# Second channel product with channels on partitions and its last 64 channels folded by one matmul, in a fused attention and mixer kernel

## The chip, the cores and the metric

One core of one Trainium2 chip runs the whole program. The metric is the device time of one execution in microseconds (us); lower is better.

## What is computed

The reference is a chain of three blocks on two batches of 768 tokens. The first, a gated linear attention with 8 heads of 40 channels, gives `x` with 320 channels. The change is in the second block and in the way its result reaches the third:

```python
def _moe_ref(x, w_tok1, w_tok2, w_ch1, w_ch2):
    xt = x.transpose(0, 2, 1)
    h = np.maximum(xt @ w_tok1, 0.0) @ w_tok2
    u = x + h.transpose(0, 2, 1)
    h2 = np.maximum(u @ w_ch1, 0.0) @ w_ch2      # 320 -> 1536 -> 320
    return (u + h2)                              # called x2 below

def _moe2_ref(x, w_val, conv_w, w_out):          # x is x2
    # gate_pre: causal convolution over 5 tokens, channel by channel
    gate = 1.0 / (1.0 + np.exp(-gate_pre))
    return (gate * (x @ w_val)) @ w_out
```

## The kernel before

The program is written by hand for each engine, in the order of its queue; semaphores join the engines. Precision comes from splitting: an fp32 value is held as a high part, rounded to the fp32r type that TensorE (PE) takes in a short pass, and a low part, the rest. A product of split operands is three matmuls (high by high, high by low, low by high). The 320 channels are kept as three groups of 128. The third group holds the last 64 channels twice, on partitions 0 to 63 and 64 to 127, so that a weight tile with its high part above and its low part below (`ch1_st`, `val_st`, `out_st`) needs two matmuls in place of three.

The 1536 tokens of both batches are worked off in four quarters (`q` = 0 to 3) of `T` = 384 tokens, three tiles of 128. For a quarter, 13 steps (`i`) follow each other. In step `i` the PE makes 128 of the 1536 hidden channels (`channel_hidden`, 8 matmuls of 384 columns, line 1172), which go to one of two banks, `shared0` and `shared1`, in turn. ScalarE (ACT) takes the high part with a relu (`h_hi`, line 824) and VectorE (DVE) the low part (`h_lo`, line 1104). Two steps later `channel_out` (line 1306) multiplies them with the second weights and adds into three banks `h2_ps`, one for each tile of tokens. There the hidden values are the stationary operand and the weights `ch2_hi`, `ch2_lo` with their 320 columns are streamed: 3 tiles by 3 matmuls of 320 columns for each of 12 hidden blocks.

So `h2` comes out with tokens on partitions, while `u`, `x2` and the third block have channels there. At a quarter's end ACT and DVE copy the banks to `h2` (`take_h2`, lines 726, 727, 1015, 1016), and the PE transposes each tile in three 128 by 128 pieces (`turn`, line 1318), into a shared bank. DVE adds `u`, which POOL (GpSimd) has put into `x2` (`residual`, line 630), in `x2_tile` (line 1023). ACT then makes the high part (`x2_high`, line 735) and DVE the low one (`x2_low`, line 1027). The table `TURN_AT` puts the transposes of quarters 0 and 2 into steps 2 and 3 of the next quarter; those of quarter 1 stand between the token products (`token_hidden`, line 1244) of the second batch. In the steps of the next quarter the convolution (DVE, lines 1038 and 1039), the value product (`value`) and the output product (`project`) of a quarter are done.

The last quarter has no next one, and its work stands alone at the end, called the tail here. The PE does three output products of quarter 2 with the transposes of quarter 3 between them, then the value product (line 1427) into three banks of its own, then the output product (lines 1436 to 1441). DVE adds the three tiles, and then does ten operations (taps) of the convolution for channel groups 0 and 1, with one low part between them. POOL makes the low parts of the other two tiles (line 651) and adds the taps of group 2 (line 660), which ACT has multiplied (line 847). The gated product (line 1055) comes after the last tap on DVE.

A list of jobs (`shared_bank_jobs`) gives the order in which the two shared banks are used; job `n` has bank `n % 2`, and `begin` makes the PE wait until job `n - 2` has been read.

Of the kernel before, what the change touches and what calls it, by code (L numbers as in the profile page):

```python
# [35 lines left out]
F32 = mybir.dt.float32  # L36
F32R = mybir.dt.float32r
# [27 lines left out]
TURN_AT = {2: (0, 1), 3: (2,)}  # L65
# [20 lines left out]
def shared_bank_jobs():  # L86
# [10 lines left out]
    for q in range(NQ):  # L97
        if q % 2 == 0:
            if q > 0:
                jobs += [("x2", q - 1, t) for t in range(TT)]  # L100
            jobs += [("u", q + k, d) for k in range(2) for d in range(3)]
        for i in range(STEPS):
# [4 lines left out]
            if q % 2 == 1 and i in TURN_AT:  # L107
                jobs += [("x2", q - 1, t) for t in TURN_AT[i]]
# [8 lines left out]
def build(nc, qT, kT, kn, vn, on, fg, ig, tok1, tok2, ch1, ch2, val, wout, conv, ident, mask, out):  # L117
# [5 lines left out]
    with ctx:  # L123
# [20 lines left out]
        ch2_hi = sb("ch2_hi", [P, FT, DM], F32R)  # L144
        ch2_lo = sb("ch2_lo", [P, FT, DM], F32R)
# [11 lines left out]
        x2 = sb("x2", [P, 3, KW - 1 + T], at=stage_at)  # L157
# [6 lines left out]
        h2 = sb("h2", [P, TT, DX])  # L164
        ht = sb("ht", [64 + D1, HG * L], at=gates_at + 4 * 4 * 3 * T)
# [48 lines left out]
        conv_sb = sb("conv_sb", [P, 3, KW])  # L214
        ident_f = ident_r[:].bitcast(F32)
# [39 lines left out]
        conv_in = sem("conv_in")  # L255
        stage_in = [sem(f"stage_in{k}") for k in range(2)]
# [153 lines left out]
        def _(sp):  # L410
# [75 lines left out]
            for u in range(2, NU):  # L486
# [3 lines left out]
                if u == 5:  # L490
                    sp.dma_start(conv_sb[:], conv).then_inc(conv_in, 16)
            for n in range(NQ * TT):
# [10 lines left out]
        def hi_lo_of(p):  # L503
# [9 lines left out]
            if name == "ch2":  # L513
                def flat(t):
                    return t[:, 4 * n:4 * n + 4, :].rearrange("p c d -> p (c d)")
                return [(raw[:, 0:4 * DM], flat(ch2_hi), flat(ch2_lo))], None
# [7 lines left out]
        def make_lo(eng, p, which="both"):  # L524
# [15 lines left out]
            if which in (0, 1):  # L540
# [9 lines left out]
        def _(pool):  # L550
# [62 lines left out]
            def residual(q):  # L613

                if q == 0:
                    pool.wait_ge(split[8], 2)
                else:
# [26 lines left out]
            for q in range(NQ):  # L644
                residual(q)
# [3 lines left out]
            for t in range(TT - 1):  # L649
                pool.wait_ge(x2_hi_ready, TT * q + t + 1)  # L650
                pool.tensor_tensor(x2_lo[:, :, tile_cols(t)], x2[:, :, KW - 1 + t * P:KW - 1 + (t + 1) * P],
# [830 lines left out]
```

## Time and profile before

| what | value |
|---|---|
| median of 3 runs | 288.86 us (288.39 to 289.34) |
| the profiled execution | 291.4 us |
| its span, first to last instruction | 289.3 us |
| mean granted TensorE clock | 0.994 of full speed |
| busy: PE, PE weight loads | 91%, 85% |
| busy: DVE, ACT, POOL | 62%, 40%, 30% |

Busy times overlap: the PE's matmuls are pipelined, and the end of one is modelled, so the distance from the start of one to the start of the next is the price of a matmul in a stream, and its duration is not. A row of the timeline gives the start, the duration, the engine, the line and the operation; equal neighbours are merged, with their number as `x6`. A full fp32 matmul is recorded as two instructions, and an fp32r one or a transpose as one.

### The profile page before, as it was taken

The page shows a single profiled execution, that of the slowest core. Times are in us where ns is not written, and L with a number is a line of the kernel's source. Part 1 is how long each engine was busy: PE and PEld are TensorE (multiplying, and loading weights), DVE is VectorE, ACT ScalarE, POOL GpSimd, SP SyncE. Part 2 cuts the span into 40 slices and gives each one's busy share as a digit, 9 for nine tenths or more (in the row PEclk, how much of TensorE's full clock was granted, in tenths as well). Part 3 has the DMA queues.
Part 4 walks back from the last instruction along what each step waited for, and adds up shares of the span by engine and source line. Part 5 has one row for each costly group of instructions (what it writes and reads, how often), then busy time and mean ns, then how long its engine had stood idle before and what let it go on. Part 6 is the DMA issues. An engine that isn't in the chain of part 4 may idle for free.

```text
span 289.3 us, 5204 instructions
## 1 busy us (share of the span) xinstructions
PE 264.7 (91%) x1964; PEld 247.3 (85%) x1964; DVE 180.0 (62%) x401; ACT 115.4 (40%) x212; POOL 85.7 (30%) x102
## 2 busy tenths in 40 slices
PE   0598788999999999999999999999999999999675
PEld 0587677679799999999999997899999999999564
DVE  7988877486878568535866303537653168742991
ACT  2664545488444432443432223322232332232731
POOL 4415578903654553155004000000040000130710
PEclk9999999999999999999999999999999999999988
DMA  7699987664765143220000010000000100000101
GB/s 219 155 274 321 302 265 219 212 198 124 208 189 132 57 142 91 84 68 3 0 0 2 3 66 2 0 0 2 0 2 23 45 1 2 0 2 0 56 13 68
DMA packets 26289, 25.68 MB, mean 89 GB/s; under 512 B 13977, under 2 KB 22009, under 8 KB 26265
## 3 DMA queue, kind: packets, MB, share of 16 engines
q1 hardware_dynamic: 21976, 18.72, 22.2%
q10 hardware_dynamic: 4288, 6.64, 7.1%
q8 instruction: 15, 0.25, 0.4%
q14 instruction: 10, 0.07, 0.1%
HBM read 23.34 MB, written 2.02 MB: 88 GB/s over the span
## 4 chain that ended last, share of the span: by engine, by line
PE 74%; DVE 7%; issue 7%; POOL 5%; ACT 4%; DMA 1%; SPq 0%; ACTq 0%; POOLq 0%; DVEq 0%
PE shared L1172 30%; PE h_ps L1306 22%; PE s_ps L1210 4%; PE hv_ps L1191 2%; PE s_ps L1244 2%; PE hv_ps L1195 2%; DVE gate L1039 2%; PE shared L1271 2%; PE h_ps L1244 2%; POOL qs L597 2%; PE shared L1221 1%; DMA mask_sb<-mask 1%; PE shared L1318 1%; DVE prob L930 1%; PE shared L1256 1%
## 5 line engine op out<-in xcount | busy, mean ns | idle before, releaser
L1104 DVE SCALAR_TENSOR_TENSOR h_lo<-shared,h_hi 128x384 fp32r<-128x384 f32 x48 | 26.5, 557 | 40.2 <-ACT h_hi L824 40.1
L1306 PE MATMUL h_ps<-ch_hi,h_hi 128*128 128x320 f32 x144 | 45.4, 315 | 0.0
L1306 PE MATMUL h_ps<-ch_hi,h_lo 128*128 128x320 f32 x144 | 44.5, 309 | 0.0
L824 ACT ACTIVATE h_hi<-shared 128x384 fp32r<-128x384 f32 x48 | 23.1, 488 | 53.2 <-PE shared L1172 50.1
L1306 PE MATMUL h_ps<-ch_lo,h_hi 128*128 128x320 f32 x144 | 44.3, 308 | 0.0
L1172 PE MATMUL shared<-u_hi,ch_hi 128*128 128x384 f32 x96 | 33.1, 344 | 0.1
L1172 PE MATMUL shared<-u_lo,ch_hi 128*128 128x384 f32 x96 | 32.6, 339 | 0.0
L1172 PE MATMUL shared<-u_hi,ch_lo 128*128 128x384 f32 x96 | 32.5, 339 | 0.0
L1210 PE MATMUL s_ps<-q_in,k_in 128*128 128x128 f32 x192 | 27.1, 300 | 3.9 <-DMA q_in<-qT 3.9
L1210 PEld LDWEIGHTS s_ps<-q_in,k_in 128*128 128x128 f32 x192 | 25.2, 211 | 6.1 <-DMA q_in<-qT 4.5
L1039 DVE SCALAR_TENSOR_TENSOR gate<-x,conv_sb,gate 128x384 f32<-128x384 f32 x44 | 29.0, 668 | 1.0
L1306 PEld LDWEIGHTS h_ps<-ch_hi,h_hi 128*128 128x128 f32 x144 | 27.1, 188 | 0.4 <-issue 0.2
L1306 PEld LDWEIGHTS h_ps<-ch_lo,h_hi 128*128 128x128 f32 x144 | 27.1, 188 | 0.0
L1306 PEld LDWEIGHTS h_ps<-ch_hi,h_lo 128*128 128x128 f32 x144 | 27.0, 188 | 0.0
L702 ACT ACTIVATE prob<-prob 128x512 f32<-128x512 f32 x24 | 14.8, 628 | 26.0 <-DVE prob L930 25.9
L942 DVE TENSOR_TENSOR prob<-s_ps,prob 128x512 f32<-128x512 f32 x24 | 16.4, 689 | 13.0 <-PE s_ps L1210 11.9
L543 POOL TENSOR_TENSOR ch_lo<-stage,ch_hi 128x640 fp32r<-128x640 f32 (+1 forms) x10 | 16.6, 1668 | 14.6 <-ACT ch_hi L673 11.8
L1195 PE MATMUL hv_ps<-prob,v_in 128*41 128x128 f32 x192 | 18.9, 285 | 0.5 <-DVE prob L942 0.5
L1172 PEld LDWEIGHTS shared<-u_hi,ch_hi 128*128 128x128 f32 x96 | 18.0, 188 | 1.2 <-DVE state L955 0.5
L1191 PE MATMUL hv_ps<-qs,apart 128*41 128x128 f32 x160 | 16.1, 276 | 2.2 <-POOL qs L597 1.7
L1172 PEld LDWEIGHTS shared<-u_hi,ch_lo 128*128 128x128 f32 x96 | 18.0, 188 | 0.0
L1172 PEld LDWEIGHTS shared<-u_lo,ch_hi 128*128 128x128 f32 x96 | 18.0, 188 | 0.0
(181 smaller groups left out, 550.3 us busy)
## 6 DMA issues: line engine op xcount, KB each, us to landing
G_all<-G_scratch SPq DMA_DIRECT2D x11, 512.0 KB, 5.8
o_sig<-on ACTq DMA_DIRECT2D x2, 960.0 KB, 6.7
k_in<-kT SPq DMA_DIRECT2D x24, 80.0 KB
q_in<-qT SPq DMA_DIRECT2D x24, 80.0 KB
kn_in<-kn SPq DMA_DIRECT2D x12, 160.0 KB, 4.3
v_in<-vn SPq DMA_DIRECT2D x12, 160.0 KB, 4.8
stage<-ch ACTq DMA_DIRECT2D x3, 640.0 KB, 4.3
out<-o_sb SPq DMA_DIRECT2D x12, 160.0 KB, 1.8
```

The costliest lines, as they stand in the source:

```text
L543: eng.tensor_tensor(lo[:, half], raw[:, half], hi[:, half].bitcast(F32), ALU.subtract).then_inc(split[p], 1)
L702: act.activation(prob[w % 4][:], prob[w % 4][:], ACT.Exp).then_inc(exp_ready, 1)
L824: act.activation(h_hi[i % 3][:], ps_of(key)[:, 0:T], ACT.Relu).then_inc(hi_ready, 1)
L942: dve.tensor_tensor(prob[w % 4][:], s_ps[g][:], prob[w % 4][:], ALU.mult).then_inc(prob_ready, 1)
L1039: return dve.scalar_tensor_tensor(out=gate[:, d, :], in0=xt, scalar=w, in1=gate[:, d, :], op0=ALU.mult, op1=ALU.add)
L1104: took(dve.scalar_tensor_tensor(out=h_lo[i % 3][:], in0=ps_of(key)[:, 0:T], scalar=0.0, in1=h_hi[i % 3][:].bitcast(F32), op0=ALU.max, op1= ...
L1172: last = pe.matmul(out_ap, w, x, start=(n == 0), stop=(n == len(terms) - 1))
L1191: pe.matmul(hv_ps[64 * g:64 * g + D1, tile_cols(j)], apart[v % 2][:, g, j * D1:(j + 1) * D1], qs[v % 2][:, tile_cols(j)], start=True, stop ...
L1195: last = pe.matmul(hv_ps[64 * g:64 * g + D1, tile_cols(j)], v_in[v % 3][:, g * HG + j, :], prob[(2 * v + g) % 4][:, tile_cols(j)], start=( ...
L1210: last = pe.matmul(s_ps[g][:, tile_cols(j)], k_in[k_buffer(u)][:, g, tile_cols(j)], q_in[k][:, tile_cols(j)], start=True, stop=True)
L1244: last = pe.matmul(tok_ps[b][e][:, 0:DM], tok1_sb[:, w], y[:, c, 0:DM], start=(c == 0), stop=(c == NC - 1))
L1306: last = pe.matmul(h2_ps[t][:, 0:DM], a[:, tile_cols(t)], w[:, f, :], start=(f == 0 and n == 0), stop=(f == FT - 1 and n == 2))
```

## The change

`channel_out` now has the weights stationary and streams the hidden values: 384 tokens are the columns, and channels come out on partitions. Channel groups 0 and 1 take three matmuls each for a hidden block. The last 64 channels have their high and low weights side by side as the 128 columns of one stationary tile, `ch2_rest`, which takes two matmuls (by `h_hi`, by `h_lo`): partitions 0 to 63 of its bank hold the product with the high weights and 64 to 127 that with the low ones. A step so has 8 matmuls of 384 columns, where it had 9 of 320. ACT copies that bank to `halves`, and `fold` multiplies it with a 0/1 matrix `twice` in one full fp32 matmul, which adds the halves and gives the sum on both. Transposes and `h2` go. `x2_sum` adds group 0 and 1 from their banks to `x2`, and group 2 from the fold's bank. `x2_high` and `x2_low` go by channel group and not by tile. The fold of quarters 0 and 2 is in step 1 of the next, and the residual of quarter 0, for which `x2` now has memory of its own, moves to step 8 of quarter 0 on POOL. In the tail the three low parts are all POOL's, and the value product takes all high parts of `x2` before the low ones.

```diff
-TURN_AT = {2: (0, 1), 3: (2,)}
+FOLD_AT = 1
+X2_HI_AT = {1: (0, 1), 2: (2,)}
+X2_LO_AT = {1: 0, 2: 1, 3: 2}
+RESIDUAL_AT = 8
...
-    return jobs + ([("out", NQ - 2, 0)] + [("x2", NQ - 1, t) for t in range(TT)]
-                   + [("out", NQ - 2, t) for t in range(1, TT)])
+    return jobs + [("fold", NQ - 1)] + [("out", NQ - 2, t) for t in range(TT)]
...
-            for t in range(TT - 1):
-                pool.wait_ge(x2_hi_ready, TT * q + t + 1)
+            for c in range(3):
+                pool.wait_ge(x2_hi_ready, 3 * q + c + 1)
...
-            def take_h2(q, t):
-                act.wait_ge(h2_full, TT * q + t + 1)
+            def take_halves(q):
+                act.wait_ge(h2_full, 3 * q + 1)
                 if q > 0:
-                    full(act, ("x2", q - 1, t))
-                act.activation(h2[:, t, 0:DM], h2_ps[t][:, 0:DM], ACT.Copy)
-                act.activation(h2[:, t, DM:DX], h2_ps[t][:, 2 * P:DM], ACT.Copy).then_inc(h2_out[t], 1)
+                    full(act, ("fold", q - 1))
+                act.activation(halves[:], h2_ps[2][:, 0:T], ACT.Copy).then_inc(h2_out[2], 1)
...
+            def x2_sum(q, d):
+                xt = x2[:, d, KW - 1:KW - 1 + T]
                 dve.wait_ge(x2_base, 3 * (q + 1))
+                if d == 2:
+                    key = ("fold", q)
+                    full(dve, key)
+                    took(dve.tensor_tensor(xt, ps_of(key)[:, 0:T], xt, ALU.add), key)
+                else:
+                    dve.wait_ge(h2_full, 3 * q + 2 + d)
+                    dve.tensor_tensor(xt, h2_ps[d][:, 0:T], xt, ALU.add).then_inc(h2_out[d], 1)
...
-                        terms = [(hi, ch2_hi), (hi, ch2_lo), (lo, ch2_hi)]
-                        for n, (a, w) in enumerate(terms):
-                            last = pe.matmul(h2_ps[t][:, 0:DM], a[:, tile_cols(t)], w[:, f, :],
+                for f in fs:
+                    for n, a in enumerate((h_hi[f % 3], h_lo[f % 3])):
+                        last = pe.matmul(h2_ps[2][:, 0:T], ch2_rest[:, f, :], a[:],
+                                         start=(f == 0 and n == 0), stop=(f == FT - 1 and n == 1))
...
+                        terms = [(ch2_hi, hi), (ch2_lo, hi), (ch2_hi, lo)]
+                        for n, (w, a) in enumerate(terms):
+                            last = pe.matmul(h2_ps[d][:, 0:T], w[:, f, tile_cols(d)], a[:],
...
-            def turn(q, t):
-                ps = begin(("x2", q, t))
-                pe.wait_ge(h2_out[t], q + 1)
-                for d in range(3):
-                    last = pe.transpose(ps[:, tile_cols(d)], h2[:, t, tile_cols(d)], ident_f[:, :])
+            def fold(q):
+                ps = begin(("fold", q))
+                pe.wait_ge(h2_out[2], q + 1)
+                pe.matmul(ps[:, 0:T], twice_sb[:], halves[:], start=True, stop=True).then_inc(shared_full, 1)
```

How it moves the queues, in two places. On the PE in quarters 1 and 3 the new rows between the hidden block of step 1 and that of step 2 are (`u_hi`, `ch_hi` are its operands, `halves` and `twice_sb` the fold's):

```order
L1176 MATMUL shared<-u_hi_70,ch_hi 128x384 [waits shared_done1]
...
L1176 MATMUL shared<-u_lo_72,ch_st 128x384
L1331 MATMUL shared<-halves,twice_sb 128x384 [waits twice_in,h2_out2,shared_done0]
L1176 MATMUL shared<-u_hi_70,ch_hi 128x384 [waits shared_done1]
...
L1307 MATMUL h_ps<-h_hi_82,ch_rest 128x384 [waits h2_out2,shared_done0]
```

The fold is a job in the rotation, so step 2's block has the bank of step 1's and waits for its reading (`shared_done1`); before, nothing stood between the blocks and step 2's had the bank of step 0's.

On DVE in the tail the rows were these (`x` is `x2`, `gate` the convolution's sum):

```order
L1023 TENSOR_TENSOR x_65<-shared,x_65 128x3x128 [waits x2_base,shared_full] x3
L1038 TENSOR_SCALAR gate<-x_65,conv_sb 128x384 [waits gv_lo_ready,gv_hi_ready,conv_in,shared_done1]
L1038 TENSOR_SCALAR gate<-x_65,conv_sb 128x384 [waits gv_hi_ready,gv_lo_ready,conv_in]
L1039 SCALAR_TENSOR_TENSOR gate<-x_65,conv_sb,gate 128x384 [waits vector_step]
L1027 TENSOR_TENSOR x_lo<-x_65,x_hi 128x3x128 [waits x2_hi_ready]
L1039 SCALAR_TENSOR_TENSOR gate<-x_65,conv_sb,gate 128x384 [waits vector_step] x7
L1055 TENSOR_TENSOR gate<-s_ps,gate 128x384 [waits gate_ready,last_full] x2
```

and with the change they are:

```order
L1030 TENSOR_TENSOR x_66<-h_ps,x_66 128x384 [waits h2_full,x2_base] x2
L1027 TENSOR_TENSOR x_66<-shared,x_66 128x384 [waits shared_full,x2_base]
L1045 TENSOR_SCALAR gate<-x_66,conv_sb 128x384 [waits gv_lo_ready,gv_hi_ready,conv_in,shared_done0]
L1045 TENSOR_SCALAR gate<-x_66,conv_sb 128x384 [waits gv_hi_ready,gv_lo_ready,conv_in]
L1046 SCALAR_TENSOR_TENSOR gate<-x_66,conv_sb,gate 128x384 [waits vector_step] x8
L1062 TENSOR_TENSOR gate<-s_ps,gate 128x384 [waits gate_ready,last_full] x2
```

The first two sums no longer wait for the PE's shared bank, and the low part has left the row of taps.

## Rows read from the trace of the kernel before

**Rows 1.** The page: busy times, and the granted clock in 40 slices.
```profile
PE 264.7 (91%) x1964; PEld 247.3 (85%) x1964; DVE 180.0 (62%) x401; ACT 115.4 (40%) x212; POOL 85.7 (30%) x102
...
PEclk9999999999999999999999999999999999999988
```
**Rows 2.** Busy us (instructions) in stretches: PE, weight loads, DVE, ACT, POOL; clock, DMA, GB/s.
```profile
228.20:266.20 38.00, 38.00 (x238) 37.62 (x238) 21.92 (x41) 11.40 (x25) 3.47 (x4) 1.00 0.00 1
266.20:289.30 23.10, 15.08 (x83) 13.61 (x81) 14.76 (x21) 9.42 (x21) 6.52 (x6) 0.93 0.12 43
```
**Rows 3.** Groups by form: count, busy us, mean ns, then idle time before them.
```profile
L1306 PE MATMUL h_ps<-ch_lo,h_hi 128*128 128x320 f32 x144 | 44.3, 308 | 0.0
...
L1306 PEld LDWEIGHTS h_ps<-ch_lo,h_hi 128*128 128x128 f32 x144 | 27.1, 188 | 0.0
...
L1244 PE MATMUL s_ps<-y,tok_sb 128*128 128x320 f32 x24 | 7.1, 433 | 0.0
```
**Rows 4.** Timeline of the PE in quarter 2: channel_out, hidden and value blocks follow.
```profile
205.62 0.31 PE L1306 MATMUL h_ps<-ch_hi,h_hi 128*128 128x320 f32 x1
...
206.93 0.34 PE L1172 MATMUL shared<-u_hi,ch_hi 128*128 128x384 f32 x1
...
208.35 0.33 PE L1172 MATMUL shared<-x_hi,val_hi 128*128 128x384 f32 x1
...
209.74 0.31 PE L1306 MATMUL h_ps<-ch_hi,h_hi 128*128 128x320 f32 x1
```
**Rows 5.** Timeline around the transposes of quarter 0 (two rows) and of quarter 1.
```profile
133.88 0.49 PE L1318 MATMUL shared<-ident_r,h 128*128 128x128 f32 x3
134.12 0.39 PE L1306 MATMUL h_ps<-ch_hi,h_hi 128*128 128x320 f32 x1
...
171.02 3.39 PE L1244 MATMUL s_ps<-y,tok_sb 128*128 128x320 f32 x12
174.25 0.49 PE L1318 MATMUL shared<-ident_r,h 128*128 128x128 f32 x3
174.58 1.24 PE L1244 MATMUL s_ps<-y,tok_sb 128*128 128x320 f32 x4
```
**Rows 6.** Timeline of quarter 1: hidden blocks of steps 1 and 2, reading of step 0's.
```profile
131.01 0.33 PE L1172 MATMUL shared<-u_hi,ch_hi 128*128 128x384 f32 x1
...
131.74 0.56 DVE L1104 SCALAR_TENSOR_TENSOR h_lo<-shared,h_hi 128x384 fp32r<-128x384 f32 x1 [1.28 <-ACT h_hi L824]
...
132.40 0.39 PE L1172 MATMUL shared<-u_hi,ch_hi 128*128 128x384 f32 x1
```
**Rows 7.** Timeline of quarter 0: DVE's exponents in step 8, the residual's new place.
```profile
112.32 3.91 DVE L930 SCALAR_TENSOR_TENSOR prob<-G_all,A_col,mask_sb 128x128 f32<-128x128 f32 x8
```
**Rows 8.** Timeline of the tail, PE and DVE.
```profile
266.23 0.31 PE L1172 MATMUL shared<-out_hi,gv_hi 128*128 128x320 f32 x1
...
268.68 1.02 DVE L1023 TENSOR_TENSOR x<-shared,x 128x384 f32<-128x384 f32 x2 [0.19 <-PE shared L1318]
...
269.74 1.78 DVE L1038 TENSOR_SCALAR gate<-x,conv_sb 128x384 f32<-128x384 f32 x2
...
279.39 0.55 DVE L1055 TENSOR_TENSOR gate<-s_ps,gate 128x384 f32<-128x384 f32 x1
...
280.55 0.63 PE L1436 MATMUL h_ps<-out_hi,gv_hi 128*128 128x320 f32 x1 [1.92 <-ACT gv_hi L749]
```
**Rows 9.** Groups of the tail: three taps and a low part while POOL works, five taps after it; POOL's own.
```profile
L1039 DVE SCALAR_TENSOR_TENSOR gate<-x,conv_sb,gate 128x384 f32<-128x384 f32 x3 | 4.1, 1386 | 0.0
...
L1027 DVE TENSOR_TENSOR x_lo<-x,x_hi 128x384 fp32r<-128x384 f32 x1 | 1.3, 1342 | 0.0
...
L1039 DVE SCALAR_TENSOR_TENSOR gate<-x,conv_sb,gate 128x384 f32<-128x384 f32 x5 | 2.8, 607 | 0.0
...
L660 POOL TENSOR_TENSOR gate<-gate,taps 128x384 f32<-128x384 f32 x3 | 3.4, 1137 | 0.4
L651 POOL TENSOR_TENSOR x_lo<-x,x_hi 128x384 fp32r<-128x384 f32 x2 | 2.1, 1074 | 13.3 <-PE shared L1318 13.3
```

More of the change, by code:

```diff
@@ L99, in shared_bank_jobs @@
             if q > 0:
-                jobs += [("x2", q - 1, t) for t in range(TT)]
+                jobs.append(("fold", q - 1))
             jobs += [("u", q + k, d) for k in range(2) for d in range(3)]
@@ L106, in shared_bank_jobs @@
                 jobs += attention(1, ATT_AT[i])
-            if q % 2 == 1 and i in TURN_AT:
-                jobs += [("x2", q - 1, t) for t in TURN_AT[i]]
+            if q % 2 == 1 and i == FOLD_AT:
+                jobs.append(("fold", q - 1))
             if q > 0 and i in VAL_AT:
@@ L539, in make_lo @@
                                   ALU.subtract).then_inc(split[p], 2 if alone else 1)
-            if which in (0, 1):
+            if which in (0, 1) and len(pairs) == 2:
+                raw, hi, lo = pairs[which]
+                eng.tensor_tensor(lo, raw, hi.bitcast(F32), ALU.subtract).then_inc(split[p], 1)
+            elif which in (0, 1):
                 (raw, hi, lo), = pairs
@@ L643, in _ @@
                     attention(1, ATT_AT[i])
-            for q in range(NQ):
+                if i == RESIDUAL_AT:
+                    residual(0)
+            for q in range(1, NQ):
                 residual(q)
@@ L788, in _ @@
                     if q > 0:
-                        for t in range(TT):
-                            x2_high(q - 1, t)
+                        for d in range(3):
+                            x2_high(q - 1, d)
                         hidden_a(q // 2)
@@ L826, in _ @@
                         attention(1, ATT_AT[i])
-                    if q % 2 == 1 and i in TURN_AT:
-                        for t in TURN_AT[i]:
-                            x2_high(q - 1, t)
+                    if q % 2 == 1 and i in X2_HI_AT:
+                        for d in X2_HI_AT[i]:
+                            x2_high(q - 1, d)
                     if q > 0 and i in SIG_AT:
@@ L836, in _ @@
                             output(q - 1, t)
-                take_h2(q, 0)
-                take_h2(q, 2)
+                take_halves(q)
             q = NQ - 1
+            for d in range(3):
+                x2_high(q, d)
             output(q - 1, 0)
-            for t in range(TT):
-                x2_high(q, t)
             act.wait_ge(conv_in, 16)
@@ L1079, in _ @@
                     if q > 0:
-                        for t in range(TT):
-                            x2_tile(q - 1, t)
+                        x2_sum(q - 1, 2)
                         hidden_a(q // 2)
@@ L1118, in _ @@
                         gated_low(q - 1, VAL_AT[i])
-                take_h2(q, 1)
+                x2_sum(q, 0)
+                x2_sum(q, 1)
             q = NQ - 1
-            for t in range(TT):
-                x2_tile(q, t)
-            done(dve, ("x2", q, TT - 1))
+            x2_sum(q, 2)
+            done(dve, ("fold", q))
             step = [None, None]
@@ L1392, in _ @@
                             turn_y(1, ATT_AT[i])
-                    if q % 2 == 1 and i in TURN_AT:
-                        turn(q - 1, TURN_AT[i][0])
+                    if q % 2 == 1 and i == FOLD_AT:
+                        fold(q - 1)
                     if q > 0 and i in VAL_AT:
@@ L1403, in _ @@
                         channel_out(q, (FT - 2, FT - 1))
-                    if q % 2 == 1 and i in TURN_AT:
-                        for t in TURN_AT[i][1:]:
-                            turn(q - 1, t)
                     if q == 0 and i in ATT_AT and ATT_AT[i] == NC:
```

115 lines of the change are left out of this document (55 added, 60 removed).

## The prediction

> **What bounds the kernel now.** I read the page first: the PE is busy 91% of the span, at full clock until the last slices [rows 1]. Busy time by stretches comes next, and the reader is to see two regimes. In quarter 3 the PE is busy all 38.0 of 38.0 us, so there a change of the PE's work is a change of the time. In the tail it is busy 15.1 of 23.1 us, and the mean clock is 0.93 [rows 2]: some other chain sets the end. Then come the prices. Since matmuls are pipelined, I take them from starts on the timeline and not from the 308 ns of a group.
>
> The tail's chain is on DVE. Let E be the end of the last channel_out, where the output product starts, 266.23. The third sum ends at 269.70, that is E + 3.47; the ten taps and a low part follow without a break, and the first gated product starts at 279.39, or E + 13.16 [rows 8]. The PE stands idle 1.92 us before its last product, waiting for the chain behind it [rows 8]. After E + 13.16 nothing is changed.
>
> The sum is made against the profiled execution's 291.4 us, 2.5 above the median of the runs; I put its differences on the median, 288.86.
>
> **1. channel_out: +3.8 us.** A block of 9 matmuls of 320 columns takes 206.93 - 205.62 = 1.31 us, 146 ns each. The block now has 8 of 384 columns. Two neighbours show blocks of just that shape: the value product takes 209.74 - 208.35 = 1.39 us (174 ns each), the hidden block before it 208.35 - 206.93 = 1.42 [rows 4]. I take 1.39, since the value block shares with the new one that nothing waits in it. That is +0.08 us a block, and there are 48, in stretches where the PE has no idle time: +3.8. With 1.42 it would be +5.3, the upper bound; the lower is 3.4, since the starts are rounded to 0.01, and below it is nothing but a cheaper matmul than any row shows. The change drops a matmul, but it adds columns: 3072 in place of 2880.
>
> A rule speaks for another outcome. The Trainium skill (Perfetto Trace Analysis, Identifying the Most-Contended Engine) says that for TensorE the busy share of the weight loads, and not that of the matmuls, tells how near it is to its limit. Read as the price, the loads would give 48 fewer of 188 ns, a gain of 9 us. The trace does not agree: starts 146 ns apart are closer than one load's 188 ns [rows 3, 4], so loads overlap, and the spacing follows the columns.
>
> **2. Transposes out, folds in, outside the tail: +0.5 us.** In quarters 1 and 3 three groups of transposes go, each 0.24 us, and the matmul behind a group starts late, which its 0.39 us against 0.31 shows [rows 5]; with 0.08 for that, 0.96 per quarter. The fold is new. Full fp32 with 320 columns costs 3.23 us for 12 records, 0.269 each, 171.02 to 174.25, and two records are one matmul [rows 3, 5]. For 384 columns I scale: 2 x 0.323 = 0.65 us. Bounds: 0.54, the price at 320 columns, and 0.8, with half a weight load exposed.
>
> The fold also brings a wait. Step 0's block ends at 131.01, and its low part is read out at 131.74 + 0.56 = 132.30; the PE takes the bank again at 132.40 [rows 6]. So a bank comes back 1.39 us after its block. Before, a block of 1.39 us lay between, and nothing was lost. Now step 2's block needs the bank of step 1's, and between them lies only the fold: it starts 1.39 us after step 1's end, of which 0.65 is the fold and 0.74 a stall. Queued behind it on the PE is all of the quarter. Per quarter +1.39 - 0.96 = +0.43; for two, +0.9. At the third place, between quarters 1 and 2, three groups of 0.33 go (174.25 to 174.58 [rows 5]) and one fold comes, with token products for cover: -0.3. Together +0.5, from 0 to +1.2.
>
> **3. POOL's residual of quarter 0 moved to step 8: +0.3.** Three POOL additions, about 1.1 us each for this shape [rows 9], now run where DVE makes 8 exponents in 3.91 us [rows 7]. In the tail, DVE operations with two SBUF operands next to POOL take 1.39 us and alone 0.61 [rows 9], so I expect DVE to come up to 2 us late there. The next hidden block's parts wait behind the exponents on ACT and DVE, but the PE has the attention and score matmuls of that step before it needs them. I take +0.3, between 0 and +1.0. At its old place POOL worked under full PE time, so nothing is gained.
>
> **4. Hidden blocks: -0.5.** The one behind a 320-column block took 1.42 us, but one behind another 384-column block 1.39 (131.01 to 132.40) [rows 4, 6]. With 384 columns everywhere the 0.03 might vanish for some 44 blocks. No row tells the reason, so I take less than half, between 0 and -1.3.
>
> **5. The tail: -2.4 us.** Group 0's sum can start before E, since its bank is complete 6 matmuls earlier. Group 1's runs from about E + 0.2 to 0.8. The fold runs on the PE from E to E + 0.65, with `halves` copied while the last 12 matmuls ran, and the third sum (0.55 us) ends at E + 1.4. So the taps start at E + 1.5 and not 3.5. Their own price changes too. The low part, 1.34 us on DVE, is gone from between them; but POOL has it now, seven operations in place of six. POOL starts at about E + 0.35, when the first high part is there: three low parts of 1.07 and four additions of 1.14 with small gaps end at E + 8.6 [rows 9]. While POOL works, DVE's taps come one per 1.3 us. The first two take 1.78 together [rows 8], to E + 3.3; then 4 in the 5.3 us to E + 8.6, and the last 4 start 0.55 apart alone: E + 10.8, against 13.16. That is -2.4. If the low part's 1.34 and the 2.0 were both gained in full, and 0.4 of contention with them, it would be -3.7; if the taps were all slow, -1.4. The PE is no bound here: fold 0.65, output products 24 x 0.146, value product 24 x 0.173, in all E + 8.3.
>
> The PE then is idle about 3.5 us before the last product, where it was 1.92. In the trace the clock fell to 1.2 GHz at that place, for about 3.2 us by the mean of 0.93 [rows 2]. I count no difference; a drop that doesn't come would give 1.6 us, one that lasts through the product would cost 0.8.
>
> **At nothing:** the copies of `h2` that go (ACT and DVE had idle time beside the PE in every quarter), the other split of the second weights on POOL and ACT (the same elements, and due several steps later), the 64 KB load of `twice`, and the order of the last value product. If DVE lost its slack, the sums of 0.55 us would show at a quarter's end; there the next hidden block, 1.39 us, covers them.
>
> **Sum:** 3.8 + 0.5 + 0.3 - 0.5 - 2.4 = +1.7 us: 293.1 for the profiled execution, 290.6 on the median.
>
> **The rivals.**
> A, *the tail gives back more than the stream costs* (ends faster). Its place is DVE's row of taps. For it: sums straight from PSUM, and no low part among the taps. If POOL holds DVE up less than in rows 9, the tail gives 3.7, and with a chain that much shorter and no clock drop 1.6 more: 3.8 + 0.5 + 0.3 - 0.5 - 5.3 = -1.2, 287.7. It decides from a tail gain of 5.0 on. Against it: POOL gets one operation more, and the idle time before the last product grows, so the clock has more cause to fall.
> B, *a matmul has one price, whatever its columns* (ends faster). At 146 ns for all, 48 fewer are -7.0 us in place of +3.8: 279.8. The value block's 174 ns speak against it. By the Trainium skill's rule on loads (above) the time would come out on this side as well.
> C, *the terms cancel*: stream +3.4, hidden blocks -1.3, tail -3.0, the rest +0.8: 288.8. Each is inside its bounds, but all have to lean one way.
> D, *new waits in the rotation*: 1.42 us a block (+5.3), the fold's stalls at +1.2, the exponents late by 1.0, no gain in hidden blocks, a tail of -2.0: +5.5, 294.4. It decides once the PE shows idle time in steps 1 to 3 or behind step 8.
> That the change does not do what it says is hardly a case: the order of the queues shows 8 matmuls a block and one fold.
>
> **How the numbers follow.** About 0.3%, 0.87 us, is what a measurement here can tell from no change. Forecast (+0.9 to +4.0) 0.47; A 0.20; B 0.03; C 0.18; D 0.12. Slower is 0.47 + 0.12 = 0.59, within 0.18, faster 0.23. The range leaves out B and the outer halves of A and D, and reaches from 287.2 to 293.6; it holds cases of both signs. The likeliest case's own range is 289.8 to 292.9.
>
> **What would show it.** In the profile after: a channel_out block from start to start at 1.39 us (right), or 1.31 and less (part 1 wrong); one fold of about 0.65 us as two records, and a PE stall of 0.7 us behind it in quarters 1 and 3 alone; hidden blocks at 1.39 or 1.42; PE idle behind step 8 of quarter 0 below 1 us; in the tail the first gated product near E + 10.8, and taps of 1.3 us beside POOL. The prediction is wrong above all if the PE's stream is shorter than before, or if the tail gives over 5.0 us.

## The result and the profile after

| | before | after |
|---|---|---|
| median, lowest to highest, us | 288.62 (288.04 to 289.34, 4 runs) | 295.98 (294.87 to 298.05, 4 runs) |
| ratio, after to before, 95% interval | | 1.026 (1.019 to 1.033) |
| profiled execution, us; its span | 291.4; 289.3 | 294.87; 293.1 |
| PE, weight loads, DVE, ACT, POOL busy | 91, 85, 62, 40, 30% | 91, 85, 62, 38, 30% |

Slower, as forecast, but by 7 us and not by 1.7: the time lies above the whole range. The four executions had spans of 293.1 to 296.2 us, so the profiled one is the fastest of them, while that of before, at 291.4, was slower than its own median by 2.5. An execution more than 1.5% above the fastest of its kernel is left out of the ratios; that is one of four in e4 below (296.81 us) and none elsewhere.

The page of the kernel after, busy times and the granted clock, answers [rows 1]:

```profile
PE 266.0 (91%) x1888; PEld 248.5 (85%) x1888; DVE 181.5 (62%) x392; ACT 112.7 (38%) x203; POOL 87.4 (30%) x103
...
PEclk9959999999989999999999999999999999999998
```

The PE has 76 records less and is busy 1.3 us more. The clock now has two dips that before did not have, near 15 and 80 us; the first costs nothing, since quarter 0 starts at 66.78 us and started at 67.00. Stretches of the kernel after, with the columns of [rows 2] (here steps 0 to 2 of quarter 0, quarter 2, and the tail):

```profile
66.78:83.02 16.24, 14.30 (x118) 13.14 (x118) 12.99 (x29) 8.02 (x15) 8.97 (x8) 0.90 0.70 194
...
191.90:232.99 41.09, 41.09 (x242) 40.98 (x241) 19.25 (x35) 11.00 (x23) 3.39 (x4) 1.00 0.04 13
...
272.00:293.10 21.10, 13.80 (x75) 12.95 (x74) 14.21 (x19) 8.86 (x19) 7.87 (x7) 0.92 0.14 48
```

**Where the time went.** I cut both executions at the same instructions of the PE (starts on the timeline), and did the same for a second profiled execution of each kernel (experiments e1 and e2 below). Lengths in us:

| stretch | before | before again | after | after again | again, after less before |
|---|---|---|---|---|---|
| up to quarter 0 | 67.00 | 66.13 | 66.78 | 66.64 | +0.51 |
| quarter 0, steps 0 to 2 | 13.39 | 13.38 | 16.24 | 14.30 | +0.92 |
| steps 3 to 7 | 23.90 | 23.89 | 24.09 | 24.15 | +0.26 |
| steps 8 to 12 | 25.31 | 25.31 | 26.44 | 26.50 | +1.19 |
| quarter 1 with the token products | 58.04 | 58.07 | 58.35 | 58.48 | +0.41 |
| quarter 2 | 40.52 | 40.47 | 41.09 | 41.08 | +0.61 |
| quarter 3, to E | 38.07 | 38.05 | 39.01 | 39.00 | +0.95 |
| E to the first gated product | 13.16 | 13.14 | 11.11 | 11.11 | -2.03 |
| from there to the end | 9.93 | 8.40 | 9.96 | 9.98 | +1.58 |

From quarter 0 on, where no wait changes, a stretch repeats to 0.13 us or less, and the table can be read as a bill. Three things stand out. Quarter 0 loses 4.2 us in the first pair, 2.9 of it in its first three steps, and 2.4 in the second, 0.9 there and 1.2 in steps 8 to 12. The tail gives 2.0 of the forecast 2.4. And the last stretch, which I took as unchanged, is 9.9 to 10.0 us in three executions and 8.4 in one: [rows 8] came from an execution of before in which the clock fell in the last product, and it does not do so in the second.

**The stream is as forecast.** Quarter 2 of the kernel after, a hidden block, a channel_out block and the next hidden block:

```profile
205.91 0.34 PE L1176 MATMUL shared<-u_hi,ch_hi 128*128 128x384 f32 x1
...
207.29 0.34 PE L1307 MATMUL h_ps<-h_hi,ch_rest 128*128 128x384 f32 x1
...
208.68 0.34 PE L1176 MATMUL shared<-u_hi,ch_hi 128*128 128x384 f32 x1
```

channel_out takes 1.39 us, and the hidden block ahead 1.38: the 0.03 that it had lost behind the old channel_out block [rows 4] is gone. The pair takes 2.77, where it took 2.73.

**The wait in steps 0 to 2.** Kernel after, timeline of POOL and DVE in step 0, then of the PE two products later (the brackets hold the idle time before, and what ended it):

```profile
71.95 0.73 POOL L548 TENSOR_TENSOR ch_rest<-stage,ch_rest 128x256 fp32r<-128x256 f32 x1
...
72.48 4.81 DVE L939 SCALAR_TENSOR_TENSOR prob<-G_all,A_col,mask_sb 128x128 f32<-128x128 f32 x8
...
72.64 2.44 POOL L548 TENSOR_TENSOR ch_lo<-stage,ch_hi 128x1024 fp32r<-128x1024 f32 x1
...
77.86 0.85 ACT L834 ACTIVATE h_hi<-shared 128x384 fp32r<-128x384 f32 x2
78.37 1.02 DVE L1110 SCALAR_TENSOR_TENSOR h_lo<-shared,h_hi 128x384 fp32r<-128x384 f32 x2 [1.07 <-ACT h_hi L834]
...
78.98 0.76 PE L1225 MATMUL shared<-wv,kn_in 128*64 128x41 f32 x16 [1.72 <-DVE h_lo L1110]
```

The same place before:

```profile
69.74 4.65 POOL L543 TENSOR_TENSOR ch_lo<-stage,ch_hi 128x640 fp32r<-128x640 f32 x3 [11.54 <-ACT ch_hi L673]
...
72.61 3.50 DVE L930 SCALAR_TENSOR_TENSOR prob<-G_all,A_col,mask_sb 128x128 f32<-128x128 f32 x8
...
77.80 0.64 PEld L1221 LDWEIGHTS shared<-wv,kn_in 128*64 128x64 f32 x16 [0.59 <-DVE h_lo L1104]
77.80 0.76 PE L1221 MATMUL shared<-wv,kn_in 128*64 128x41 f32 x16 [0.40 <-DVE h_lo L1104]
```

The second weights come in pieces, and for each piece POOL makes the low part in two operations. They were two halves of 640 columns. With the new layout they are 1024 columns (groups 0 and 1) and 256 (`ch2_rest`): the same elements, in one long operation and a short one, and in this step it is the long one. DVE's exponents, 8 operations of 0.34 us in their median, run beside it. How long the longest of them lasts can be read from the line view of the exponents of this step; first before, then after:

```profile
L930 DVE SCALAR_TENSOR_TENSOR prob<-G_all,A_col,mask_sb x8: 337/338/1654, 72.6 to 75.8; 128x128 f32<-128x128 f32 x8
```

```profile
L939 DVE SCALAR_TENSOR_TENSOR prob<-G_all,A_col,mask_sb x8: 337/340/2468, 72.5 to 76.5; 128x128 f32<-128x128 f32 x8
```

(ns, shortest, median and longest.) One exponent takes 2.47 us beside POOL's 2.44; before, one took 1.65 beside POOL's third operation. The Trainium skill (SBUF — State Buffer, Who interferes with whom) says that a DVE instruction with two SBUF inputs contends with a GpSimd instruction that reads SBUF, through an interface that both share. The traces agree: the 0.34 us become 2.47. The exponents end later, the hidden values behind them on ACT and DVE too, and the PE waits 1.72 us in place of 0.40. In this execution the clock then fell to 1.2 GHz from 79.7 us, for 3.4 us, which the 0.90 of the first stretch above shows; in the second (e2) the wait was 1.23 and the clock stayed full. Of the 1.94 us between the two, 1.44 is more busy time of the PE (14.30 against 12.86 us) and 0.5 more waiting.

**The tail.** Kernel after, from the fold on:

```profile
272.00 0.81 PE L1331 MATMUL shared<-halves,twice_sb 128*128 128x384 f32 x2
...
272.48 3.10 POOL L660 TENSOR_TENSOR x_lo<-x,x_hi 128x384 fp32r<-128x384 f32 x3 [11.08 <-ACT x_hi L746]
...
272.91 0.56 DVE L1027 TENSOR_TENSOR x<-shared,x 128x384 f32<-128x384 f32 x1
...
273.51 2.30 DVE L1045 TENSOR_SCALAR gate<-x,conv_sb 128x384 f32<-128x384 f32 x2
...
275.72 7.47 DVE L1046 SCALAR_TENSOR_TENSOR gate<-x,conv_sb,gate 128x384 f32<-128x384 f32 x8
...
277.36 3.71 POOL L669 TENSOR_TENSOR gate<-gate,taps 128x384 f32<-128x384 f32 x3
...
283.11 0.55 DVE L1062 TENSOR_TENSOR gate<-s_ps,gate 128x384 f32<-128x384 f32 x1
...
284.27 0.44 PE L1443 MATMUL h_ps<-out_hi,gv_hi 128*128 128x320 f32 x1 [3.79 <-ACT gv_hi L759]
```

E is 272.00, the taps start at E + 1.5, as forecast, and the gated product at E + 11.1, forecast 10.8. POOL's seven operations end at E + 9.1 and not 8.6, which fits the 0.3 us. The first two taps, 1.78 us in [rows 8], take 2.30 here, with POOL's third low part beside them (e11 takes it away).

### The profile page after: what moved, and what is told of

Same layout as the page of the kernel before. It is cut to its first block, busy times and chain, and to the rows that moved or that the text cites. A ratio compares the mean times of both kernels' runs of the same rounds, so it can differ in the third digit from the quotient of the medians.

```text
span 293.1 us, 5022 instructions
## 1 busy us (share of the span) xinstructions
PE 266.0 (91%) x1888; PEld 248.5 (85%) x1888; DVE 181.5 (62%) x392; ACT 112.7 (38%) x203; POOL 87.4 (30%) x103
## 4 chain that ended last, share of the span: by engine, by line
PE 70%; DVE 10%; issue 6%; POOL 4%; ACT 4%; DMA 3%; SPq 0%; ACTq 0%; POOLq 0%; DVEq 0%
PE shared L1176 27%; PE h_ps L1318 16%; PE h_ps L1307 5%; PE s_ps L1214 4%; DVE prob L939 4%; DVE gate L1046 2%; PE h_ps L1248 2%; PE s_ps L1248 2%; PE hv_ps L1195 2%; PE shared L1275 2%; PE hv_ps L1199 2%; PE shared L1225 2%; DMA mask_sb<-mask 1%; DMA stage<-val 1%; POOL qs L606 1%
## 5 line engine op out<-in xcount | busy, mean ns | idle before, releaser
L1318 PE MATMUL h_ps<-h_lo,ch_hi 128*128 128x384 f32 x96 | 32.6, 340 | 0.0
L1318 PE MATMUL h_ps<-h_hi,ch_hi 128*128 128x384 f32 x96 | 32.6, 340 | 0.0
L1318 PE MATMUL h_ps<-h_hi,ch_lo 128*128 128x384 f32 x96 | 32.6, 340 | 0.0
L1046 DVE SCALAR_TENSOR_TENSOR gate<-x,conv_sb,gate 128x384 f32<-128x384 f32 x44 | 29.6, 681 | 1.0
L951 DVE TENSOR_TENSOR prob<-s_ps,prob 128x512 f32<-128x512 f32 x24 | 16.3, 689 | 10.8 <-PE s_ps L1214 9.5
L939 DVE SCALAR_TENSOR_TENSOR prob<-G_all,A_col,mask_sb 128x128 f32<-128x128 f32 x40 | 20.4, 579 | 0.0
L1318 PEld LDWEIGHTS h_ps<-h_hi,ch_hi 128*128 128x128 f32 x96 | 18.3, 191 | 0.0
L1318 PEld LDWEIGHTS h_ps<-h_hi,ch_lo 128*128 128x128 f32 x96 | 18.3, 191 | 0.0
L1318 PEld LDWEIGHTS h_ps<-h_lo,ch_hi 128*128 128x128 f32 x96 | 18.3, 191 | 0.0
```

Source lines behind the costliest of these rows:

```text
L939: last = dve.scalar_tensor_tensor(out=prob[(2 * u + g) % 4][:, tile_cols(j)], in0=G_all[u % 2][:, tile_cols(h)], scalar=A_col[:, col:col + ...
L951: dve.tensor_tensor(prob[w % 4][:], s_ps[g][:], prob[w % 4][:], ALU.mult).then_inc(prob_ready, 1)
L1046: return dve.scalar_tensor_tensor(out=gate[:, d, :], in0=xt, scalar=w, in1=gate[:, d, :], op0=ALU.mult, op1=ALU.add)
L1318: last = pe.matmul(h2_ps[d][:, 0:T], w[:, f, tile_cols(d)], a[:], start=(f == 0 and n == 0), stop=(f == FT - 1 and n == 2))
```

## The experiments

All kernels ran beside runs of the kernel before on the same chip; ratios are to these, with the 95% interval; they are not the quotients of the medians to the last digit. e1 to e4 ran on one chip, e5 to e8 on a second, e9 to e11 on a third, with medians of the kernel before of 289.33, 288.63 and 289.08 us, so a difference of medians between these groups holds the chips' difference too, and the ratios are the fairer measure there. My theory after the result was that three things had been missed or sized wrong: POOL's long operation beside the exponents, the clock in the last product, and the residual. The rival was that the stream itself is dearer than its spacing shows, and the differences in quarter 0 are scatter.

### e1, e2: both kernels again, unchanged

> The kernel before, unchanged, for a second profile. Its profiled execution on record took 291.4 us, 2.5 more than its median. Theory 1 (the trace on record is typical, the runs just differ by a constant outside the program): the new profile has a span within 0.5 us of 289.3. Theory 2 (the execution on record was slow inside the program): the new span is 286 to 287.5 us, and the 2 to 3 us are missing at one place in the first 70 us or between steps 0 and 3 of quarter 0, with a clock or a load wait there.

> The changed kernel, unchanged, for a second profile and more runs. It ran between 294.9 and 298.1 us. If the clock in quarter 0 is what scatters, spans and mean clocks go together, and the PE falls to half clock at a place behind a stall of about 2 us in steps 0 to 2 of quarter 0. Median expected 295 to 297 us.

Before again: 288.87 us (10 runs), ratio 0.999 (0.997 to 1.001), span 286.8. After again: 293.47 us (4 runs, 292.99 to 296.81), ratio 1.017 (1.011 to 1.024), span 291.2. So the change costs 5 us here by its ratio (4.1 by the medians) and cost 7 in the first comparison, with intervals that just overlap. Theory 2 of e1 held for the size and not for the place: of the 2.5 us, 0.9 lie ahead of quarter 0, 1.5 in the last stretch, and nothing in steps 0 to 3. The expectation for e2 missed: its median is below 295, the wait in quarter 0 was 1.23 us, and the clock did not fall there. The second pair of traces is the bill above. The last product in e1, then in e2 (columns of [rows 2]):

```profile
279.60:283.10 3.50, 3.50 (x24) 3.50 (x24) 2.10 (x5) 1.30 (x3) 0.00 (x0) 1.00 0.00 0
```

```profile
282.40:287.50 5.10, 5.08 (x24) 5.07 (x24) 2.12 (x5) 1.33 (x4) 0.00 (x0) 0.67 0.00 0
```

The same 24 matmuls take 3.5 us at full clock and 5.1 with most of it at 1.2 GHz.

### e3: the small part of a piece first

```diff
-              (1, 0): (5, 0), (1, 1): (5, 1), (1, 2): (6, 0), (1, 3): (6, 1),
+              (1, 0): (5, 1), (1, 1): (5, 0), (1, 2): (6, 1), (1, 3): (6, 0),
```

POOL makes the 256 columns in the step of the exponents, and the 1024 one step later.

> The changed kernel, with the two unequal low parts of the second weights (1024 and 256 columns) in the other order on POOL for pieces 5 and 6: the small one comes in the attention step where the large one was. Theory A (POOL's 2.4 us operation beside DVE's exponents makes the PE wait 1.9 us and lets the clock fall for 3.4 us): the exponents of step 0 take 3.5 us or less in place of 4.8, the PE stall before step 1's block falls from 1.9 to 0.6 us or less, the full clock stays, and the time falls by 2.5 to 3.5 us against the changed kernel. Rival B (the stall comes from ACT's later load and high part): no change, within 0.5 us.

291.97 us (5 runs), ratio 1.008 (1.005 to 1.012). Exponents and PE in step 0:

```profile
71.11 1.47 POOL L548 TENSOR_TENSOR ch_rest<-stage,ch_rest 128x256 fp32r<-128x256 f32 x2
71.63 2.67 DVE L939 SCALAR_TENSOR_TENSOR prob<-G_all,A_col,mask_sb 128x128 f32<-128x128 f32 x8
...
76.42 0.64 PEld L1225 LDWEIGHTS shared<-wv,kn_in 128*64 128x64 f32 x16 [0.19 <-issue]
```

The 8 exponents take 2.67 us, no wait on DVE is left, and steps 0 to 2 take 12.99 us, against 14.30 in e2 and 13.38 in e1. The same elements, by the same engine, in another place: 1.3 us. The other traces bear it out. The five with the long operation beside these exponents (after, e2, e4, e5, e6) take 14.30 to 16.24 us for steps 0 to 2, the five with the short one (e3, e8 to e11) 12.92 to 13.12, and the three of the kernel before (before, e1, e7) 13.37 to 13.39. So 1.3 us is the least that it costs, and the cause is shown; the rival falls for it. The fall of the whole time, forecast at 2.5 to 3.5 us, is 1.5 by the medians and 2.6 by the ratios; the clock stayed full in quarter 0, as expected, but in this execution it fell 0.9 us ahead of the last product, which lost 1.1 us more than in e2.

### e4: the residual in step 10 instead of 8

`RESIDUAL_AT = 10`, nothing else.

> The changed kernel with the residual of quarter 0 in step 10 and not in step 8 on POOL. Theory: beside DVE's exponents it makes them take 6.2 in place of 3.9 us and costs the PE 0.4 to 0.8 us in steps 8 to 11; in step 10 there are no exponents, so 0.3 to 1.0 us less than the changed kernel. Rival: in step 10 it delays POOL's gate products, and the gain is nothing or up to 0.5 us of loss.

293.36 us (4 runs), ratio 1.013 (1.009 to 1.017). Exponents of step 8, in the kernel after and in e4:

```profile
115.11 6.17 DVE L939 SCALAR_TENSOR_TENSOR prob<-G_all,A_col,mask_sb 128x128 f32<-128x128 f32 x8
```

```profile
113.82 3.97 DVE L939 SCALAR_TENSOR_TENSOR prob<-G_all,A_col,mask_sb 128x128 f32<-128x128 f32 x8
```

Steps 8 to 12 take 25.67 us, against 26.50 in e2: the residual costs 0.83 in step 8. The median alone could not show it (293.36 against 293.47). This trace loses 0.5 us more than e2's in steps 0 to 2, and 1.0 in the tail, with 6.8 us at half clock. The stretch shows it.

### e5: the fold in step 2

`FOLD_AT = 2`, `X2_HI_AT = {1: (0, 1), 3: (2,)}`: behind the hidden block of step 2 and not between those of steps 1 and 2.

> The changed kernel with the fold of quarters 0 and 2 in step 2 of the next quarter, where the first channel_out block stands behind it, and not in step 1. Theory: the fold's 0.65 us alone does not cover the 1.4 us in which step 1's bank comes back, so a stall of 0.7 us goes in each of quarters 1 and 3, and the time falls by 1.4 us. Rival: the stall only moves to the next hidden block, gain below 0.3 us.

292.04 us (4 runs), ratio 1.012 (1.006 to 1.019). The stall in quarter 1 of the kernel after, then e5 at its fold:

```profile
136.46 0.81 PE L1331 MATMUL shared<-halves,twice_sb 128*128 128x384 f32 x2
...
137.79 0.44 PE L1176 MATMUL shared<-u_hi,ch_hi 128*128 128x384 f32 x1 [0.53 <-DVE h_lo L1110]
```

```profile
138.75 0.84 PE L1331 MATMUL shared<-halves,twice_sb 128*128 128x384 f32 x2
139.13 0.63 PE L1307 MATMUL h_ps<-h_hi,ch_rest 128*128 128x384 f32 x1
```

From the fold's start to the next block were 1.33 us, 0.65 of it the fold; in e5 nothing waits. Quarter 3 falls from 39.00 to 38.27 us, and quarter 1 up to the tokens from 42.64 to 41.81. The stall was 0.7 to 0.8 us in each of two quarters, as worked out from [rows 6]. This execution had a fall of the clock at 80.8 us, as the one of after, so its span of 293.3 says less than those stretches.

### e6, e7: the PE kept busy ahead of the last product

Twenty matmuls of 384 columns (8 in e7, in the kernel before) that write a bank that nobody reads stand on the PE between the value product and the wait for the gate.

```diff
+            done(pe, ("out", q - 1, 1))
+            for n in range(WARM):
+                pe.matmul(ps_of(("out", q - 1, 1))[:, 0:T], val_st[:, 0:P], x2_hi[:, 2, :], start=True, stop=True)
             for d in range(3):
```

> The changed kernel with 20 matmuls of 384 columns (3.5 us) added to the PE's idle 3.9 us before the last output product; they write a shared bank that nothing reads any more, so the output is unchanged. Theory (the idle time lets the clock fall to 1.2 GHz for the last product): full clock to the end, the last product takes 3.5 in place of 5.0 to 6.2 us, and the time falls by 1.5 to 2.7 us although the PE does more. Rival: the clock has other reasons or the last product waits for the vector and scalar engines anyway, within 0.4 us.

> The kernel before with 8 such matmuls (1.4 us) in its 1.9 us of idle time before the last product. In one of its two profiles the clock was full there and the span 2.5 us shorter (1.6 of it there), in the other it was half. Theory: the executions agree better, and the median falls by 0.5 to 1.2 us. Rival: no change within 0.3 us.

After with it: 293.15 us (4 runs), ratio 1.014 (1.007 to 1.020). Before with it: 288.57 us (10 runs), ratio 0.998 (0.995 to 1.002). The last product of e6, then of e7:

```profile
284.00:287.60 3.60, 3.51 (x24) 3.52 (x24) 2.19 (x5) 1.39 (x4) 0.00 (x0) 1.00 0.00 0
```

```profile
279.60:283.10 3.50, 3.48 (x24) 3.48 (x24) 2.12 (x5) 1.32 (x3) 0.00 (x0) 1.00 0.02 5
```

It runs at full clock in both. In the kernel before this gains nothing in the median. In the kernel after the trace has the 1.6 us, but the median is only 0.3 us below e2's, and the ratio 0.4% (1.1 us), within the intervals. The trace of e6 lost 1.5 us against e2's in quarter 0, 0.5 in steps 0 to 2 and 1.0 in steps 3 to 7, where more of POOL's work met the next exponents:

```profile
92.04 2.40 POOL L549 TENSOR_TENSOR ch_lo<-stage,ch_hi 128x1024 fp32r<-128x1024 f32 x1 [4.73 <-ACT ch_rest L683]
...
95.86 0.81 POOL L586 TENSOR_TENSOR wv<-v_in,w_col 128x328 f32<-128x328 f32 x1 [0.20 <-DMA v_in<-vn]
...
97.10 1.27 POOL L607 TENSOR_TENSOR qs<-q_in,decay 128x512 f32<-128x512 f32 x1
```

```profile
92.76 6.97 DVE L940 SCALAR_TENSOR_TENSOR prob<-G_all,A_col,mask_sb 128x128 f32<-128x128 f32 x8
```

In the profiled execution after, the long operation began at 92.61 us and the exponents only at 93.97, 1.36 us behind it and not 0.72, and they took 3.72. The next step's work on POOL (the last two rows above) there began at 98.17, after the exponents; in e6 it began in their midst. So where POOL's work falls against DVE's shifted by 0.6 to 1.1 us between executions of the same program up to there, and each shift became a wait. e6 alone decided little, and e8 and e9 put the question again.

### e8, e9: all mended, with the busy PE and without

e8 is the kernel after with the edits of e3, e4, e5 and e6; e9 has `WARM = 0`.

> The changed kernel with all four: the small low part first, the residual in step 10, the fold in step 2, the PE kept busy before the last product. If the causes are separate, their gains add to 1.5 + 0.4 + 1.4 + 1.9, about 5 us less than the changed kernel's 293.5, so 288 to 289 us, level with the kernel before or up to 1 us below it. Rival: the gains overlap or one brings a new wait, 290 to 291 us.

> The mended kernel of e8 without the 20 added matmuls, that is with the small low part first, the residual in step 10 and the fold in step 2. Theory: without them the clock falls in the 3.9 us of idle time, and the last product takes 5.0 to 6.2 and not 3.5 us, so the median is 1.5 to 2.5 us above e8's 287.1: 288.6 to 289.6. Rival (the clock plays no part in the median, as e7 gave no gain): within 0.4 us of e8.

e8: 287.12 us (12 runs, 285.71 to 287.62), ratio 0.994 (0.991 to 0.997), span 285.2. e9: 289.21 us (12 runs, 287.68 to 291.85), ratio 1.001 (0.998 to 1.003), span 287.4. The last product in each, with the idle time before it:

```profile
277.98 0.41 PE L1447 MATMUL h_ps<-out_hi,gv_hi 128*128 128x320 f32 x1 [0.34 <-ACT gv_hi L760]
```

```profile
277.82 0.60 PE L1447 MATMUL h_ps<-out_hi,gv_hi 128*128 128x320 f32 x1 [3.88 <-ACT gv_hi L760]
```

```profile
277.90:281.50 3.60, 3.52 (x24) 3.52 (x24) 2.17 (x5) 1.38 (x4) 0.00 (x0) 1.00 0.00 0
```

```profile
277.80:283.60 5.80, 5.78 (x24) 5.80 (x24) 2.02 (x5) 1.22 (x3) 0.00 (x0) 0.55 0.00 0
```

The two traces are equal to 0.2 us up to that product, and then differ by the 2.2 us of the clock. The medians differ by 2.1, the ratios by 0.7% (1.9 us; the two ran on different chips). This is the clean measurement of that cost. e8 came out below its forecast of 288 to 289 us, and e9 within its own. Against e2, e8 gives 6.0 us in its span: 1.4 in steps 0 to 2, 0.8 in steps 8 to 12, 1.0 in quarter 1 with the tokens, 0.7 in quarter 3, 1.6 in the last product, the rest ahead of quarter 0 and in rounding. By its ratio the mended kernel is 1.8 us faster than before (1.0 to 2.6), or 0.6%.

### e10: fewer columns

11 of the 12 hidden blocks are multiplied for 320 of the 384 tokens only.

```diff
-                        last = pe.matmul(h2_ps[2][:, 0:T], ch2_rest[:, f, :], a[:],
+                        w_ = T if f == 0 else DM
+                        last = pe.matmul(h2_ps[2][:, 0:w_], ch2_rest[:, f, :], a[:, 0:w_],
```

and the same for groups 0 and 1.

> The mended kernel of e8, with 11 of the 12 hidden blocks of a quarter multiplied for 320 of its 384 tokens only: the second channel product of the other 64 tokens is left out but for its first block. Still 8 matmuls a block, with the weights stationary. Theory (a matmul costs its columns): 147 ns in place of 173 each, 8 x 44 x 0.0267 = 9.4 us less; and if hidden blocks behind 320-column blocks are slow for that reason, they go back from 1.39 to 1.42 us, +1.2: 8.2 to 9.4 us below e8. Rival (the price hangs on the operands' roles or on the weight load): gain below 4 us.

278.07 us (4 runs), ratio 0.966 (0.960 to 0.971), with as many matmuls and weight loads as e8. The median is 9.05 us below e8's, 8.2 by the ratios (another chip), 8.7 by the two spans. Quarter 2, which takes 38.74 us, against 41.09 in e8:

```profile
192.99 0.34 PE L1177 MATMUL shared<-u_hi,ch_hi 128*128 128x384 f32 x1
...
194.38 0.31 PE L1309 MATMUL h_ps<-h_hi,ch_rest 128*128 128x320 f32 x1
...
195.55 0.34 PE L1177 MATMUL shared<-u_hi,ch_hi 128*128 128x384 f32 x1
```

A block of 8 takes 1.17 us, 147 ns each, against 1.39. The price is the columns. The hidden block takes 1.39 us behind a block of 320 columns too, so the 1.42 of [rows 4] did not come from the width of the block ahead. What differs still is which operand is stationary there, among other things; none was tried by itself.

### e11: the third low part on DVE

e8, but the low part of group 2 in the tail goes from POOL to DVE, behind the first tap:

```diff
             next_tap(0, 0)
+            dve.wait_ge(x2_hi_ready, 3 * q + 3)
+            dve.tensor_tensor(x2_lo[:, 2, :], x2[:, 2, KW - 1:KW - 1 + T],
+                              x2_hi[:, 2, :].bitcast(F32), ALU.subtract).then_inc(x2_lo_last, 1)
             next_tap(1, 0)
```

> The mended kernel of e8 with the third low part of the tail on DVE, between its first two taps, and not on POOL. Theory (one port for both, so each POOL operation costs DVE one slow tap): POOL's row gets 1.1 us shorter, one tap fewer runs at 1.3 us (-0.7), and DVE gets an operation of 0.6 to 1.3 us more: the first gated product moves by -0.1 to +0.6 us. Rival (the prediction's own step, DVE's row loses what is taken from it): +1.3 us.

286.33 us (8 runs), ratio 0.992 (0.989 to 0.995).

```profile
269.74 0.55 DVE L1145 TENSOR_TENSOR x_lo<-x,x_hi 128x384 fp32r<-128x384 f32 x1
...
270.21 0.41 DVE L1047 TENSOR_SCALAR gate<-x,conv_sb 128x384 f32<-128x384 f32 x1
```

The low part takes 0.55 us on DVE while POOL pauses, and the second tap 0.41. The gated product comes at 277.94 with E at 267.11, that is E + 10.83, against 11.13 in e8: 0.3 us earlier, more than the theory's 0.1, and the rival's +1.3 did not come. The median is 0.8 below e8's (0.6 by the ratios), but their intervals overlap, so the step from e8 is not shown; that e11 is faster than before, by 1.5 to 3.2 us, is.

## Why the prediction was right in sign and wrong in size

The likeliest case held for the sign, and for the mechanism of each of its terms but two, which it put at nothing. On the second pair of traces, where +1.7 was forecast and +4.4 measured (span 286.8 to 291.2):

| step of the prediction | forecast | measured | from |
|---|---|---|---|
| 1 and 4, channel_out and hidden blocks | +3.3 | +2.4 | quarter 2 alone, +0.61, four times |
| 2, transposes out, folds in | +0.5 | +0.1 | quarters 1 and 3 less 0.61 each |
| 3, residual in step 8 | +0.3 | +0.8 | e4 |
| "at nothing": the split of the second weights | 0 | +0.9 | quarter 0, less the stream and the residual |
| 5, the tail up to the gated product | -2.4 | -2.0 | E to the first gated product |
| 5, the clock in the last product | 0 | +1.6 | the last stretch |
| ahead of quarter 0 | 0 | +0.5 | the first stretch; scatter, e3 has -0.2 |

That the miss is not larger is in part luck: the first two rows came 1.3 us cheaper than forecast. In the first pair the spans differ by 3.8 us (289.3 to 293.1). There the last stretch adds nothing, since both executions had the half clock, and steps 0 to 2 alone add 2.9. The rest of the 7 us lies between executions: that of before was 2.5 us above its median, and that of after 1.1 below.

**Right.** The price of a block, 1.39 us by its neighbour in [rows 4], held to 0.01. Rival B, that a matmul has one price, is refuted by the trace after and by e10. The Trainium skill (Perfetto Trace Analysis, Identifying the Most-Contended Engine) names the busy share of the weight loads, beside the rate of floating-point work, as what tells how near TensorE is to its limit. Read as a price, as the prediction tried it, that gives the wrong sign here: quarter 2 has 12 loads fewer and takes 0.61 us more, and 64 columns fewer at the same number of loads made it 2.35 us shorter (e8 to e10). The hidden blocks gained about all that they could, -1.3, the bound and not my -0.5. The fold, 0.65 us, and the stall behind it were right in place and size. The 0.4 too much in step 2 comes between quarters 1 and 2, where 0.8 us went and not 0.3: the token products are 0.35 shorter, as worked out, and the products behind them another 0.44 (9.17 to 8.73 us), by smaller waits. That these went with the copies of `h2` on ACT and DVE is likely and not shown. The residual did what step 3 said; I took 0.3 between 0 and 1.0, and it was 0.8, because two waits of the PE came of it, 0.35 us each at 122.9 and 129.8 us (in e4 both are gone), and I had hoped that the attention products would cover them.

**Wrong, the step that failed:** "the other split of second weights on POOL and ACT (the same elements, and due several steps later)" stood at nothing. I asked who waits for these weights, and nobody does for steps; I did not ask who works beside POOL while it makes them. The one who pays is DVE, and the PE behind it. [Rows 7] and [rows 9] had the fact, and step 3 used it for the residual, yet not for these operations. It costs 1.3 us against the short operation in that place (e3 against e2), 0.9 against the 640 columns of the kernel before (the row above), and in the profiled execution, where the wait grew to 1.72 us and the clock fell behind it, 2.9 against before.

**Wrong, the term that was mis-sized:** "I count no difference" for the clock. I had seen that the idle time before the last product would grow from 1.92 to 3.5 us (it is 3.79), and that a drop costs 1.6; but the trace of before already held one, and I took it as the rule. It was not: the next execution had 1.90 us of idle time and full clock (e1), and filling that gap in the kernel before gains nothing in its median (e7). With 3.8 to 3.9 us of idle time the clock fell around the start of the last product in every profiled execution without the extra matmuls (after, e2 to e5, e9). So the sum was made against an execution whose 1.6 us of half clock its median does not seem to hold, and most of the tail's gain was paid back there. The 0.8 for a drop that lasts through the product was too low as well: in e3 it cost 1.1 more than in e2.

**Rivals.** A did not come: POOL held DVE up as in [rows 9]. Of D the mechanism came, "new waits in the rotation", with "the exponents late"; its 294.4 lies between the medians of e2 and of the first comparison, but by other terms: its blocks of 1.42 us did not come, and it has no clock in it. C is out, with its tail of -3.0.

**Left open.** The first comparison gave 1.026 and the second 1.017. The profiled execution after was 1.8 us longer than that of e2, and its steps 0 to 2 alone 1.9; why two of the other three executions of that comparison are 2 to 3 us longer still no trace shows. Their mean granted clocks, 0.970 and 0.980, stand on either side of the profiled one's 0.977, so these do not settle it.

## What to carry to other kernels

A change that regroups work on POOL is not free, even when the elements are the same and nobody waits for the result: look at how much of POOL's time falls beside a chain of short operations on DVE, since one that reads two tensors may last as long as POOL's. When you shorten a chain ahead of the last products, look at how long the PE then stands idle, and take the clock's price from the granted clock of more than one execution. And measure a profiled execution against the median first: a baseline 2.5 us above it may hold something that most executions do not have, as here 1.5 us in the last stretch.

## What was not expected of the hardware

The clock fell behind single pauses. With idle times of 3.8 to 3.9 us ahead of the last product it fell to 1.2 GHz in all six executions, between 1.7 us ahead of the product's start and 0.3 behind it; with 1.9 us in one execution of two; and with 20 useless matmuls in the gap (3.5 us of work, 0.34 us of idle time left) not at all. Those matmuls are worth 1.9 to 2.1 us in the mended kernel (e9 to e8), and eight of them nothing in the kernel before (e7).

A DVE operation of 0.34 us took 2.47 us beside one of POOL that took 2.44. In e3 the longest exponent, beside 256 columns, took 0.82 us. Short operations on POOL are no remedy by themselves: the residual is three of about 1.1 us, no exponent beside them took over 1.36 us, and the eight still took 6.17 us and not 3.97 (e4). So how late a chain of short DVE operations comes follows from how much of POOL's time lies beside it.

A hidden block of 8 matmuls took 1.42 us behind blocks in which the hidden values were stationary, and 1.39 behind blocks in which the weights were, at 384 and at 320 columns (e10). Why is open.
